# Turning a first-phase block's rows in five runs across its tiles instead of six pieces within them

**Trace summary.** How to read it: one execution, slowest core, us unless ns; L and a number is a source line. 1 busy time by engine, 2 the same in 40 slices (tenths; PEclk the granted TensorE clock), 3 DMA queues, 4 the chain that set the end, 5 groups by cost and what they waited for, 6 DMA issues and landing times.

```text
span 1242.4 us, 23150 instructions
## 1 busy us (share of the span) xinstructions
PE 1216.6 (98%) x8140; PEld 1181.0 (95%) x8140; DVE 797.8 (64%) x2194; ACT 657.3 (53%) x1735; POOL 423.7 (34%) x541
## 2 busy tenths in 40 slices
PE   6799999999999999999999999999999999999998
PEld 5799999999999999999999999999999999999998
DVE  5565565777665577655556777765556777766655
ACT  5455544444566666444545665644445556655554
POOL 0133342343343254332333245421212444433331
PEclk9899999999999999999999999999999999999999
DMA  8856432333445342223323322222222232222220
GB/s 292 260 177 190 151 123 72 96 113 123 144 146 163 125 134 80 75 78 125 120 79 123 97 93 88 92 72 74 77 78 87 74 107 93 92 95 87 73 77 34
DMA packets 85948, 139.16 MB, mean 112 GB/s; under 512 B 11256, under 2 KB 53859, under 8 KB 85788
## 3 DMA queue, kind: packets, MB, share of 16 engines
q1 hardware_dynamic: 78216, 118.67, 30.2%
q0 software_dynamic: 7616, 18.99, 4.7%
HBM read 81.37 MB, written 59.03 MB: 113 GB/s over the span
## 4 chain that ended last, share of the span: by engine, by line
PE 95%; DVE 2%; DMA 1%; POOL 1%; ACT 1%; issue 0%; SPq 0%; ACTq 0%; POOLq 0%
PE bank L809 21%; PE bank L810 9%; PE bank L790 8%; PE bank L797 7%; PE bank L798 7%; PE bank L794 7%; PE bank L791 7%; PE bank L869 5%; PE bank L813 4%; PE bank L905 4%; PE bank L843 2%; PE bank L928 2%; PE bank L812 2%; PE bank L889 2%; PE bank L926 1%; PE bank L851 1%
## 5 line engine op out<-in xcount | busy, mean ns | idle before, releaser
L1189 DVE SCALAR_TENSOR_TENSOR ht<-bank,ht 128x384 fp32r<-128x384 f32 x528 | 294.2, 557 | 369.3 <-ACT ht L1000 360.7
L1000 ACT ACTIVATE ht<-bank 128x384 fp32r<-128x384 f32 x528 | 259.8, 492 | 499.1 <-PE bank L798 497.5
L809 PE MATMUL bank<-w,ht 128*128 128x384 f32 x1320 | 420.8, 368 | 0.5 <-DVE ub L1197 0.2
L810 PE MATMUL bank<-w,ht 128*128 128x192 f32 x1320 | 330.9, 251 | 0.0
L1436 POOL TENSOR_TENSOR ub<-ub,tmp 128x576 f32<-128x576 f32 x87 | 124.6, 1433 | 451.1 <-DVE ub L1197 309.6
L809 PEld LDWEIGHTS bank<-w,ht 128*128 128x128 f32 x1320 | 248.8, 188 | 11.2 <-issue 10.4
L810 PEld LDWEIGHTS bank<-w,ht 128*128 128x128 f32 x1320 | 252.2, 191 | 0.0
L790 PE MATMUL bank<-uth,w1h 128*128 128x384 f32 x528 | 188.8, 358 | 0.1
L797 PE MATMUL bank<-uts,w1s 128*128 128x384 f32 x528 | 178.8, 339 | 0.6 <-DVE uts L1222 0.6
L794 PE MATMUL bank<-utl,w1h 128*128 128x384 f32 x528 | 178.6, 338 | 0.5 <-DVE utl L1214 0.5
L791 PE MATMUL bank<-uth,w1l 128*128 128x384 f32 x528 | 178.5, 338 | 0.0
(11 more groups left out here) (121 smaller groups left out, 2018.8 us busy)
## 6 DMA issues: line engine op xcount, KB each, us to landing
ub<-x_two SPq DMA_DIRECT2D x44, 288.0 KB, 3.0
mix<-mixed SPq DMA_DIRECT2D x44, 288.0 KB, 3.2
out<-ub SPq DMA_DIRECT2D x43, 288.0 KB
xin<-in_x SPq DMA_DIRECT2D x12, 864.0 KB, 7.1
x_conv<-xin SPq DMA_DIRECT2D x12, 756.0 KB
f1t<-f_copy SPq DMA_DIRECT2D x44, 198.0 KB, 2.5
vch<-v_split SPq DMA_DIRECT2D x42, 192.0 KB
mixed<-rowk SPq DMA_DIRECT2D x88, 74.2 KB
```

The costliest lines, as they stand in the source:

```text
L809: e.matmul(dn[t][:, 0:2 * D], hh, w2[ph][:, m, :], start=(m == 0), stop=False)
L810: mm = e.matmul(dn[t][:, 0:D], hl, w2[ph][:, m, 0:D], start=False, stop=False)
L1000: e.activation(hth[q % 4], up[q % 3][:, 0:TOK], ACT.Relu).then_inc(act_h, 1)
L1189: e.scalar_tensor_tensor(htl[q % 4], up[q % 3][:, 0:TOK], 0.0, hth[q % 4].bitcast(F32), ALU.max, ALU.subtract).then_inc(dve_l, 1)
```

**Starting point.**

| what | value |
|---|---|
| median of three runs | 1243.46 us |
| span of the profiled execution | 1242.4 us |
| TensorE matmuls (PE), busy | 1216.6 us, 98% of the span |
| VectorE (DVE), busy | 797.8 us, 64% |
| ScalarE (ACT), busy | 657.3 us, 53% |
| chain that ended last, share of TensorE | 95% |
| idle time of TensorE ahead of the transposes (L843) | 3.7 us in all, once, in the first block |
| the two ScalarE copies of 64x256 and 64x128 in a second-phase block, together | 0.65 us |
| a row of three ScalarE copies of 128x192 | 0.84 us |
| VectorE subtraction of 128x384 into `utl` (L1214), mean | 550 ns |

**Computes.**

```python
def reference(x, weight, U, V, w_ch1, w_ch2, w_ch1b, w_ch2b):        # shortened
    x = causal_conv(x, softmax(weight))          # x: (4, 4224, 192), 8 heads, 7 taps
    # first phase
    h = x.transpose(0, 2, 1) @ U @ V             # rank 32 over the sequence
    u = x + h.transpose(0, 2, 1)
    x = u + np.maximum(u @ w_ch1, 0.0) @ w_ch2   # 192 -> 768 -> 192
    # second phase
    u = x + np.real(np.fft.fft(np.fft.fft(x, axis=1), axis=2))
    un = (u - mean(u)) / np.sqrt(var(u) + 1e-6)  # over the 192 channels
    return u + np.maximum(un @ w_ch1b, 0.0) @ w_ch2b
```

**Modification.** A block's rows are seen as one row of 576 numbers (three tiles of 192 channels). Five runs of it are transposed instead of six pieces: columns 0-127, 384-511 and 512-575 into bank 0, columns 128-255 and 256-383 into bank 1. Bank 1 then holds a mixture: channels 128-191 of tile 0 above channels 0-63 of tile 1, and channels 64-127 of tile 1 above channels 128-191 of tile 1. Copies sort them out: ScalarE makes two from bank 0 and four from bank 1 (before: one each), VectorE two and four subtractions (before: one each). For tile 1 the high parts in `uts` now lie on partitions 64 to 127 and the low parts on 0 to 63, the other way round than for tiles 0 and 2. TensorE waits for both banks' copies before the first use, and for both banks' subtractions before the third matmul.

```diff
@@ tensor: up_slot
                 if m == 0:
                     copied(e, ("turn", n, 0))
+                    if ph == 0:
+                        copied(e, ("turn", n, 1))
                 e.matmul(o, w1h[ph][:, c], uth[:, par], start=True, stop=False)
                 e.matmul(o, w1l[ph][:, c], uth[:, par], start=False, stop=False)
                 if m == 0:
                     taken(e, ("turn", n, 0))
+                    if ph == 0:
+                        taken(e, ("turn", n, 1))
                 e.matmul(o, w1h[ph][:, c], utl[:, par], start=False, stop=False)
@@ tensor: turn
-                for half in range(2):
-                    m, c = ((128, slice(0, 128)), (64, slice(128, D)))[half]
-                    o, q = empty(e, ("turn", n, half))
-                    for t in range(TB):
-                        mm = e.transpose(o[0:m, t * 128:(t + 1) * 128], u_slot(n)[:, t, c], ident[:])
-                    mm.then_inc(pe_tb[q], 1)
+                u = u_slot(n).rearrange("p t d -> p (t d)")
+                o, q = empty(e, ("turn", n, 0))
+                e.transpose(o[:, 0:128], u[:, 0:128], ident[:])
+                e.transpose(o[:, 128:256], u[:, 384:512], ident[:])
+                e.transpose(o[0:64, 256:TOK], u[:, 512:TB * D], ident[:]).then_inc(pe_tb[q], 1)
+                o, q = empty(e, ("turn", n, 1))
+                e.transpose(o[:, 0:128], u[:, 128:256], ident[:])
+                e.transpose(o[:, 128:256], u[:, 256:384], ident[:]).then_inc(pe_tb[q], 1)
@@ scalar: turned_high
-                copy(uth[:, par], o[:, 0:TOK]).then_inc(act_tb[q], 1)
+                if phase(n) == 0:
+                    copy(outer_tiles(uth, par, 0, 128), o[:, 0:256].rearrange("p (t q) -> p t q", t=2))
+                    copy(uts[0:64, par, 256:TOK], o[0:64, 256:TOK]).then_inc(act_tb[q], 1)
+                else:
+                    copy(uth[:, par], o[:, 0:TOK]).then_inc(act_tb[q], 1)
                 o, q = full(e, ("turn", n, 1))
                 if phase(n) == 0:
-                    copy(uts[0:64, par], o[0:64, 0:TOK]).then_inc(act_tb[q], 1)
+                    copy(uth[0:64, par, 128:256], o[64:128, 0:128])
+                    copy(uth[64:128, par, 128:256], o[0:64, 128:256])
+                    copy(uts[0:64, par, 0:128], o[0:64, 0:128])
+                    copy(uts[64:128, par, 128:256], o[64:128, 128:256]).then_inc(act_tb[q], 1)
@@ vector: turned_low, low(out, turned, high) is one subtraction
-                e.tensor_tensor(utl[:, par], o[:, 0:TOK], uth[:, par].bitcast(F32), ALU.subtract).then_inc(tb_free[q], 1)
+                if phase(n) == 0:
+                    low(outer_tiles(utl, par, 0, 128), o[:, 0:256].rearrange("p (t q) -> p t q", t=2),
+                        outer_tiles(uth, par, 0, 128))
+                    low(uts[64:128, par, 256:TOK], o[0:64, 256:TOK], uts[0:64, par, 256:TOK]).then_inc(tb_free[q], 1)
...
-                    e.tensor_tensor(uts[64:128, par], o[0:64, 0:TOK], uts[0:64, par].bitcast(F32), ALU.subtract)\
-                        .then_inc(tb_free[q], 1)
+                    low(utl[0:64, par, 128:256], o[64:128, 0:128], uth[0:64, par, 128:256])
+                    low(utl[64:128, par, 128:256], o[0:64, 128:256], uth[64:128, par, 128:256])
+                    low(uts[64:128, par, 0:128], o[0:64, 0:128], uts[0:64, par, 0:128])
+                    low(uts[0:64, par, 128:256], o[64:128, 128:256], uts[64:128, par, 128:256]).then_inc(tb_free[q], 1)
```

More of the change, by code:

```diff
@@ L539, in spectrum_parts, with outer_tiles @@
             return [tiles[:, 0], tiles[:, 1:TB]]
-        def outer_tiles(t, par, p0):
-            return t[p0:p0 + 64, par].rearrange("p (t q) -> p t q", t=TB)[:, 0::2, :]
+        def outer_tiles(t, par, p0, rows=64):
+            return t[p0:p0 + rows, par].rearrange("p (t q) -> p t q", t=TB)[:, 0::2, :]
         block_ctx = ctx.enter_context(nc.Block())
@@ L1212, in turned_low, with low @@
                 par = n % 2
+                def low(out, turned, high):
+                    return e.tensor_tensor(out, turned, high.bitcast(F32), ALU.subtract)
                 o, q = copied(e, ("turn", n, 0))
-                e.tensor_tensor(utl[:, par], o[:, 0:TOK], uth[:, par].bitcast(F32), ALU.subtract).then_inc(tb_free[q], 1)
+                if phase(n) == 0:
+                    low(outer_tiles(utl, par, 0, 128), o[:, 0:256].rearrange("p (t q) -> p t q", t=2),
+                        outer_tiles(uth, par, 0, 128))
+                    low(uts[64:128, par, 256:TOK], o[0:64, 256:TOK], uts[0:64, par, 256:TOK]).then_inc(tb_free[q], 1)
+                else:
+                    low(utl[:, par], o[:, 0:TOK], uth[:, par]).then_inc(tb_free[q], 1)
                 o, q = copied(e, ("turn", n, 1))
                 if phase(n) == 0:
-                    e.tensor_tensor(uts[64:128, par], o[0:64, 0:TOK], uts[0:64, par].bitcast(F32), ALU.subtract)\
-                        .then_inc(tb_free[q], 1)
+                    low(utl[0:64, par, 128:256], o[64:128, 0:128], uth[0:64, par, 128:256])
+                    low(utl[64:128, par, 128:256], o[0:64, 128:256], uth[64:128, par, 128:256])
+                    low(uts[64:128, par, 0:128], o[0:64, 0:128], uts[0:64, par, 0:128])
+                    low(uts[0:64, par, 128:256], o[64:128, 128:256], uts[64:128, par, 128:256]).then_inc(tb_free[q], 1)
                 else:
```

**Effect.** The edit cost 2.4% of the run time.

The changed kernel takes 1273.24 us (median of four runs, 1272.67 to 1273.93) against 1243.65 us (four runs of the kernel before beside it): a ratio of 1.024 with a 95% interval of 1.0225 to 1.0254, or 29.6 us. The profiled executions span 1271.2 and 1242.4 us. The forecast was 1250.5 us: the direction is right, the loss is four times as large.

What follows compares the result with a forecast made beforehand. The prediction took TensorE to bound the kernel: stalls of 8.1 and 3.6 us less 2.0 us gained gave +9.7 us, lowered to +7. From 1243.5 us it predicted 1250.5 us, between 1242.5 and 1256.0.

Steps and rivals of the forecast that it cites:

- TensorE bounds the kernel: Whole kernel: TensorE is busy 98% of the span and carries 95% of the chain of waits, so stalls before it add time.
- one transpose is worth 0.11 us a block: First-phase blocks: five transposes instead of six save TensorE 0.11 us each, at most 4.8 us over 44 blocks.
- the 18 blocks where ScalarE starts behind the convolved pieces: First matmul with `utl`: subtractions end near 108.45, weights were loaded at 108.01; stall about 0.45 us each, 8.1 us in all.
- the eight where the Fourier group wants bank 1: Bank 1, wanted at 524.84, would come free near 525.25; stall some 0.45 us in each of 8 blocks, 3.6 us.
- 2.35 us from the first copy to the last subtraction: Chain ahead of TensorE: 1.4 us for ScalarE's six copies plus 0.95 us for VectorE's last four subtractions.
- 0.2 us for each further 64x128 operation: Small operations: a subtraction costs 294 ns, about 0.2 us when the next overlaps it.
- The stall per block, forecast at 0.45 us: TensorE's wait for the subtractions, about 0.45 us in each of 18 blocks with convolved pieces and 8 with a Fourier group.
- the plain blocks: The other 18 first-phase blocks: about 0.3 us of slack, so each keeps its 0.11 us, 2 us gained in all.
- the forecast's sum of +9.7 us: Whole kernel: two stall terms less the gain of unstalled blocks, +8.1 + 3.6 - 2.0 = +9.7 us.
- The last step down, +9.7 to +7: Final forecast: lowered from +9.7 to +7 us because the pitches of small operations might have been set too long.

**Why the forecast had the right sign and the wrong size.**

**The main cause of the measured time.** The change saves TensorE 0.11 us a block and lets the chain from ScalarE's first copy of turned rows to VectorE's last subtraction grow from 1.66 to 2.90 us. In 25 of the 26 blocks that have convolved pieces or a Fourier group TensorE wanted the rows 1.9 to 2.0 us after that first copy, and there it stood still for 1.0 to 1.2 us each. Less the 0.11 us saved, that is a loss of 1.0 us a block: 17.4 us in the 18 blocks where ScalarE first copies convolved pieces for the next batch, and 6.3 us (7.9 without a difference outside the turn in one of them) in the eight with a Fourier group. With the changed turn merely started earlier, in front of the hidden slice and the convolved pieces, the same code took 1246.1 instead of 1273.2 us.

**Right: TensorE bounds the kernel, and one transpose is worth 0.11 us a block.** With the five transposes alone the kernel took 1240.5 us, ratio 0.9968, and each block was some 0.11 us shorter.

**Right: which blocks stall, and on what.** The forecast named the 18 blocks where ScalarE starts behind the convolved pieces and the eight where the Fourier group wants bank 1. Both stood out in the trace, with the first matmul on `utl` and the first of `group_in` waiting for the last subtraction. With the pieces put behind the turned rows, the loss in each of the 18 fell from 1.02 to 0.13 us and the kernel took 1259.2 us.

**The step that failed: 2.35 us from the first copy to the last subtraction.** The forecast made it up of 1.4 us for ScalarE's six copies and 0.95 us for VectorE's last four subtractions. Measured were 1.67 and 1.23 us. It had taken 0.2 us for each further 64x128 operation, "when the next overlaps it". The distances were 0.285 us on ScalarE and 0.30 us on VectorE, their whole duration, so the chain took 2.90 us. The stall per block, forecast at 0.45 us, is what is left over when 1.93 us of room are taken off; an error of 0.55 us in a term of 2.35 us more than doubled it. The 0.11 us from the last subtraction to TensorE's load had been left out as well. The terms of the sum became 17.4 instead of 8.1 us and 6.3 instead of 3.6 us.

**The consequence: the plain blocks.** These, with neither pieces nor a group, were to have 0.3 us of slack and to keep their 0.11 us, 2 us in all. The longer chain used the slack up: the weight load waited 0.29 us, the block came out 0.13 us longer, and with the first block and two in which VectorE starts late the 17 lost 4.1 us.

**Why nothing overlapped.** Two of these small operations in a row on one engine overlapped by 0.1 us only when they started at the same partition on every side. The four copies of bank 1 are the four pairings of lower and upper half, so each changes a side. With as many operations of the same sizes, but all of bank 1's on partitions 0 to 63, the distances fell to 0.16 us and to 0.20 to 0.21 us, and the kernel took 1254.0 us: 9.8 us above the kernel before, 19.8 us less than the change cost. (That this comes so near to the forecast's sum of +9.7 us is in part luck: the 26 blocks lost 7.1 us where the sum had 11.7, and the rest lay in the first block and elsewhere.) With twelve operations on six unmixed transposes, where the last three in a row share their partitions, it took 1260.3 us. For VectorE the Trainium skill states such a rule (VectorE: DVE Perf Modes, section "Two Vector instructions with no wait between them"): an instruction whose input or output in a memory starts in another group of 32 partitions than the last one there is held until all earlier ones have finished. By that rule all four subtractions of bank 1 are held, and the trace agrees, 0.30 us from start to start with 0.29 us of duration; in ScalarE's rows the same pattern shows, which the page does not speak of.

**The profile before had the number.**

```profile
405.49 0.65 ACT L990 ACTIVATE uts<-bank 64x256 fp32r<-64x256 f32 x2
...
406.71 0.42 DVE L1220 TENSOR_TENSOR uts<-bank,uts 64x256 fp32r<-64x256 f32 x1
...
407.14 0.29 DVE L1222 TENSOR_TENSOR uts<-bank,uts 64x128 fp32r<-64x128 f32 x1
...
632.81 0.84 ACT L990 ACTIVATE tmp<-bank 128x192 f32<-128x192 f32 x3 [1.43 <-PE bank L813]
```

In a second-phase block ScalarE's copy of 64x256 on the lower half and its copy of 64x128 on the upper half took 0.65 us together, just the sum of their durations, 0.37 and 0.27 us, and of the two subtractions behind them the second starts when the first has ended. Three copies of 128x192, all from partition 0, took 0.84 us where their durations add up to 1.0 us. The forecast's 0.2 us would fit operations of the second kind; those of the change are of the first.

**The last step down, +9.7 to +7.** It was a hedge that the small steps might have been set too long. They had been set too short, so it went the wrong way.

**Not the cause.** With the earlier waits alone the kernel took 1244.2 us, ratio 1.0001. The granted clock is 0.996 before and after. Splitting the copies alone cost 0.4% and splitting the subtractions alone 0.9%: neither engine carries it alone. These two splits were made on the six unmixed transposes.

**Not tried.** VectorE could start on bank 1 before the last of its four copies. It would then read the bank while ScalarE still reads it. By the Trainium skill (PSUM — Partial Sum Buffer, section "PSUM bank collisions raise a hardware error") that is an error, even between two reads, when both engines are on the same 32 partitions of the bank at the same time, and none when they are on different ones. No run here shows either.

**What to carry to other kernels.**

When work moves off the bounding engine onto others, time the whole chain from its first start to the engine's need, not the engines' busy shares (here 53% and 64%), and compare it with the room in the tightest block of each kind; what exceeds the room is paid in full, block by block. Price a small operation by the rows of a pair that changes partitions as yours will: here its whole duration if the start partition changed between 0 and 64, 0.1 us less if it did not. And when a gain is eaten by such a stall, start the chain earlier: one move in program order gave back 27 of 29.6 us, and used only where it was free it gave a kernel 0.17% faster than before (0.12% with the earlier start and the six pieces).

**What the runs showed of the hardware.**

- On ScalarE, 64x128 copies (0.27 us each) follow each other after 0.16 to 0.17 us when they start at the same partition in source and target, and after 0.27 to 0.29 us when either side changes between partition 0 and 64. One changed side costs as much as two, and a target tile or bank of another name costs nothing.
- On VectorE, 64x128 subtractions (0.27 to 0.29 us each) follow after 0.20 us and 0.30 us in the two cases.
- A ScalarE copy of 128x128 lasts as long as one of 64x128, 0.27 us, so two half-height copies that sort halves, 0.285 us each, cost more of the chain (0.57 us) than three full-height ones at 0.16 us (0.48 us).
